# Attention and feed-forward on one core: a pair's last 64 token rows are turned in another PSUM bank, and the sums' 1e-9 moves to ScalarE

**Trace summary.** How to read it: one execution, slowest core, us unless ns; L and a number is a source line. 1 busy time by engine, 2 the same in 40 slices (tenths; PEclk the granted TensorE clock), 3 DMA queues, 4 the chain that set the end, 5 groups by cost and what they waited for, 6 DMA issues and landing times.

```text
span 912.5 us, 14494 instructions
## 1 busy us (share of the span) xinstructions
PE 816.5 (89%) x5104; PEld 733.1 (80%) x5104; DVE 434.9 (48%) x775; ACT 307.7 (34%) x688; POOL 219.3 (24%) x145
## 2 busy tenths in 40 slices
PE   0089989999998994699999999999999999999976
PEld 0076766777666672699999999999999999999976
DVE  5566676666667663452353144313522542243243
ACT  1265555655555551332321231112112211311222
POOL 4383777667765500000000000000000000000000
PEclk9999999999999997799999999999999999999989
DMA  7896877888778723530200120011002100200000
GB/s 245 237 198 147 189 169 170 213 195 186 175 176 193 160 48 120 163 116 1 70 1 1 38 68 1 1 58 47 1 1 65 41 1 18 64 1 1 23 14 34
DMA packets 69961, 83.18 MB, mean 91 GB/s; under 512 B 13088, under 2 KB 52256, under 8 KB 69920
## 3 DMA queue, kind: packets, MB, share of 16 engines
q1 hardware_dynamic: 69920, 82.61, 35.5%
HBM read 44.84 MB, written 9.44 MB: 59 GB/s over the span
## 4 chain that ended last, share of the span: by engine, by line
PE 55%; DMA 3%; DVE 2%; issue 1%; ACT 0%; POOL 0%; SPq 0%; DVEq 0%; ACTq 0%
PE ps_y L808 7%; PE ps_y L806 7%; PE ps_y L807 7%; PE ps_h L806 7%; PE ps_h L808 7%; PE ps_h L807 7%; PE ps_ring L806 4%; PE ps_ring L808 3%; PE ps_ring L807 3%; DMA x_tok<-x_scratch 3%; PE ps_ring L818 1%; DVE spare L962 1%; PE ps_y L828 1%; DVE x_lo L947 0%; DVE spare L968 0%
## 5 line engine op out<-in xcount | busy, mean ns | idle before, releaser
L941 DVE SCALAR_TENSOR_TENSOR h_lo<-ps_h,h_hi 128x384 fp32r<-128x384 f32 x96 | 53.5, 557 | 293.8 <-ACT h_hi L884 293.8
L547 DVE TENSOR_REDUCE neg_max<-ps_scores 128x1 f32<-128x576 f32 (+1 forms) x160 | 120.4, 753 | 89.2 <-PE ps_scores L384 87.7
L884 ACT ACTIVATE h_hi<-ps_h 128x384 fp32r<-128x384 f32 x96 | 47.2, 492 | 321.4 <-PE ps_h L808 321.4
L474 ACT ACTIVATE probs<-ps_scores,neg_max 128x576 f32<-128x576 f32 (+1 forms) x160 | 118.5, 741 | 109.6 <-DVE neg_max L547 87.7
L383 PE MATMUL ps_scores<-qk 128*128 128x288 f32 (+1 forms) x320 | 105.7, 345 | 47.0 <-DMA qk<-parts 31.9
L806 PE MATMUL ps_h<-normed_hi,w_hi 128*128 128x384 f32 x384 | 129.7, 338 | 1.4 <-DVE normed_lo L936 1.4
L806 PE MATMUL ps_y<-h_hi,w_hi 128*128 128x384 f32 x384 | 129.8, 338 | 0.0
L808 PE MATMUL ps_h<-normed_hi,w_lo 128*128 128x384 f32 x384 | 129.1, 336 | 0.0
L807 PE MATMUL ps_h<-normed_lo,w_hi 128*128 128x384 f32 x384 | 129.0, 336 | 0.0
L808 PE MATMUL ps_y<-h_hi,w_lo 128*128 128x384 f32 x384 | 128.4, 334 | 0.0
L807 PE MATMUL ps_y<-h_lo,w_hi 128*128 128x384 f32 x384 | 128.4, 334 | 0.0
(11 more groups left out here) (87 smaller groups left out, 1280.4 us busy)
## 6 DMA issues: line engine op xcount, KB each, us to landing
raw<-in_qk SPq DMA_DIRECT2D x16, 576.0 KB, 4.2
swapped<-in_qk SPq DMA_DIRECT2D x64, 144.0 KB, 4.9
qk<-parts SPq DMA_DIRECT2D x32, 256.0 KB, 5.5
x_tok<-x_scratch SPq DMA_DIRECT2D x32, 256.0 KB, 3.1
qk<-parts SPq DMA_DIRECT2D x16, 432.0 KB, 6.1
qk<-parts SPq DMA_DIRECT2D x48, 144.0 KB, 5.8
qk<-parts SPq DMA_DIRECT2D x16, 288.0 KB, 6.8
out_dram<-spare SPq DMA_DIRECT2D x24, 192.0 KB, 1.9
```

Of the source, the lines that this page charges most:

```text
L474: act.activation(p[0:rows, h, :].rearrange("p (c n) -> p c n", c=2), ps_scores[h][0:rows, :, 0:NC], ACT.Exp, bias=neg_max[0:rows, par, t, ...
L547: dve.tensor_reduce(neg_max[0:rows, par, t, h:h + 1], ps_scores[h][0:rows, :, 0:NC], AX.XY, ALU.max, negate=True).then_inc(max_ready, 1)
L884: act.activation(h_hi[:, f % 2, :], ps_h[f % 2][:, 0:CH], ACT.Relu).then_inc(h_hi_ready, 1)
L941: dve.scalar_tensor_tensor(out=h_lo[:, f % 2, :], in0=ps_h[f % 2][:, 0:CH], scalar=0.0, in1=h_hi[:, f % 2, :].bitcast(F32), op0=ALU.max, o ...
```

**Old kernel.**

| | us |
|---|---|
| median of 3 runs | 913.96 |
| lowest, highest | 911.12, 914.16 |
| profiled execution, its own time | 914.28 |
| span in its trace | 912.5 |
| busy: PE, VectorE, ScalarE, POOL | 816.5, 434.9, 307.7, 219.3 |

**Reference program.**

```python
scores = scale * np.matmul(q_rot, k_rot.transpose(0, 1, 3, 2))
scores = scores - np.max(scores, axis=-1, keepdims=True)
attn = np.exp(scores)
attn = attn / (np.sum(attn, axis=-1, keepdims=True) + 1e-09)
return np.matmul(attn, v).astype(np.float32)
...
xn = (x - mu) / np.sqrt(var + 1e-06) * g_ln
ch = np.maximum(xn @ w_ch1, 0.0) @ w_ch2
return (x + ch).astype(np.float32)
...
val = x @ w_val
return (gate * val @ w_out).astype(np.float32)
```

**Change tried.**

- `ps_turn[2]`, the tails' bank, gets a second use: the last 64 tokens of a pair are turned into its columns 128 to 255 (`tail_tokens`), no longer into `ps_out`. The tails' own transposes use its columns 0 to 127.
- On TensorE the step ("last tokens", 1) stands right behind ("last tokens", 0), ahead of the scores of tile 4; it waits until the tails' tile 1 has been copied out. The tails' turn of tile 2 now waits until the 64 tokens have been read. The next values wait for the first multiply alone, since the second no longer reads `ps_out`.
- On VectorE ("last tokens", 1) stands right behind ("last tokens", 0) as well, ahead of head 1's copy of tile 2.
- ScalarE adds 1e-9 to the sums in a new step, ("last sums", 0), behind its first copy of `o_t` and ahead of the exp of tile 1, and writes a tile of its own (`safe_sums`). VectorE waits for that and takes the reciprocals.

```diff
--- before.py
+++ after.py
@@ -28,6 +28,7 @@
 UNITS = 2 * NQ
 GROUPS = 3 * NQ
 HEAD0, HEAD1, TAILS = 0, 1, 2
+TOKENS_AFTER = 2
 
 
 
@@ -46,13 +47,13 @@
     ("scores", 0, 2), ("last values", 1, 0), ("turn", HEAD0, 1),
     ("scores", 1, 2), ("turn", HEAD1, 1), ("turn", TAILS, 1),
     ("scores", 0, 3), ("last rest", 1, 0),
-    ("scores", 1, 3), ("turn", HEAD0, 2), ("last tokens", 0, 0),
+    ("scores", 1, 3), ("turn", HEAD0, 2), ("last tokens", 0, 0), ("last tokens", 1, 0),
     ("scores", 0, 4), ("turn", HEAD1, 2), ("turn", TAILS, 2),
-    ("scores", 1, 4), ("last tokens", 1, 0), ("turn", HEAD0, 3),
+    ("scores", 1, 4), ("turn", HEAD0, 3),
 ]
 ACT_ORDER = [
     ("exps", 0, 0), ("last turn", HEAD0, 4),
-    ("exps", 1, 0), ("last out", 0, 0),
+    ("exps", 1, 0), ("last out", 0, 0), ("last sums", 0, 0),
     ("exps", 0, 1), ("turn", HEAD0, 0),
     ("exps", 1, 1),
     ("exps", 0, 2), ("turn", HEAD0, 1),
@@ -70,8 +71,8 @@
     ("scores", 0, 2), ("turn", TAILS, 0),
     ("scores", 1, 2), ("turn", HEAD1, 1),
     ("scores", 0, 3), ("turn", TAILS, 1),
-    ("scores", 1, 3), ("last tokens", 0, 0), ("turn", HEAD1, 2),
-    ("scores", 0, 4), ("turn", TAILS, 2), ("last tokens", 1, 0),
+    ("scores", 1, 3), ("last tokens", 0, 0), ("last tokens", 1, 0), ("turn", HEAD1, 2),
+    ("scores", 0, 4), ("turn", TAILS, 2),
     ("scores", 1, 4),
 ]
 
@@ -192,12 +193,14 @@
                    x_tok_both[:, :, :, :].rearrange("p a t n -> p (a t n)")[:, 0:SLAB]]
         neg_max = sb("neg_max", [P, 2, NQ, 2])
         sums = sb("sums", [P, 2, NQ, 2])
+        safe_sums = sb("safe_sums", [P, NQ, 2])
         inv = sb("inv", [P, NQ, 2])
         o_t = sb("o_t", [P, S])
 
         ps_scores = [psum(f"ps_scores{h}", [P, 2, 512]) for h in range(2)]
         ps_turn = [psum(f"ps_turn{g}", [P, 512]) for g in range(3)]
         ps_out = psum("ps_out", [P, 512])
+        tail_tokens = ps_turn[TAILS][0:TAIL, P:2 * P]
 
         tables_loaded = sem("tables_loaded")
         ident_loaded = sem("ident_loaded")
@@ -222,7 +225,8 @@
         head1_ready = sem("head1_ready")
         out_ready = sem("out_ready")
         out_copied = sem("attn_out_copied")
-        inv_step = sem("inv_step")
+        sums_ready = sem("sums_ready")
+        inv_ready = sem("inv_ready")
         tokens_turned = sem("tokens_turned")
         tokens_ready = sem("tokens_ready")
         stored = [sem(f"stored{n}") for n in range(2)]
@@ -393,6 +397,8 @@
                     at_least(pe, head0_ready, NQ * pair + t)
                 else:
                     at_least(pe, head1_ready, 2 * NQ * pair + 2 * t + g - 2)
+                if g == TAILS and t == TOKENS_AFTER:
+                    at_least(pe, tokens_ready, 2 * pair)
                 apart(pe, passed)
                 if g == TAILS:
                     last = pe.transpose(ps_turn[g][:, 0:rows], p[0:rows, FULL * P:FULL * P + 2 * TAIL], ident[0:rows, 0:rows])
@@ -411,7 +417,7 @@
                     pe.wait_ge(head1_ready, 2 * NQ * pair + 2 * tiles)
                     if c == 0:
                         pe.wait_ge(v_loaded[par], V_LOADS * (j + 1))
-                        at_least(pe, tokens_ready, 2 * pair)
+                        at_least(pe, tokens_ready, 2 * pair - 1)
                     else:
                         pe.wait_ge(out_copied, 2 * pair + 1)
                 for n in range(2, FULL + 1) if rest else range(2):
@@ -423,16 +429,18 @@
                 if rest:
                     last.then_inc(out_ready, 1)
 
-            def tokens(pair, n):
+            def tokens(pair, n, more):
+
 
                 pe.wait_ge(out_copied, 2 * pair + 2)
-                at_least(pe, tokens_ready, 2 * pair + n)
+                if n == 1:
+                    at_least(pe, head1_ready, 2 * NQ * (pair + 1) + (2 * TOKENS_AFTER if more else 0))
                 apart(pe, passed)
                 if n == 0:
                     for t in range(FULL):
                         last = pe.transpose(ps_out[:, t * P:(t + 1) * P], o_t[:, t * P:(t + 1) * P], ident[:, :])
                 else:
-                    last = pe.transpose(ps_out[0:TAIL, 0:P], o_t[:, FULL * P:S], ident[:, :])
+                    last = pe.transpose(tail_tokens, o_t[:, FULL * P:S], ident[:, :])
                 last.then_inc(tokens_turned, 1)
 
             def walk(steps, pair, j, par):
@@ -450,7 +458,7 @@
                     elif kind == "last rest":
                         values(before, jb, pb, x, rest=True)
                     elif kind == "last tokens":
-                        tokens(before, x)
+                        tokens(before, x, not isinstance(pair, int) or pair < PAIRS)
 
             walk(first(PE_ORDER), 0, 0, 0)
             walk(PE_ORDER, 1, 0, 1)
@@ -485,6 +493,11 @@
                 act.wait_ge(out_ready, 2 * pair + c + 1)
                 at_least(act, tokens_turned, 2 * pair)
                 act.copy(o_t[:, c * NC:(c + 1) * NC], ps_out[:, 0:NC]).then_inc(out_copied, 1)
+
+            def guard_sums(pair, par):
+                act.wait_ge(probs_ready, UNITS * (pair + 1))
+                at_least(act, inv_ready, pair)
+                act.activation(safe_sums[:, :, :], sums[:, par, :, :], ACT.Copy, bias=1e-9).then_inc(sums_ready, 1)
 
             def walk(steps, pair, j, par):
                 for kind, x, y in steps:
@@ -496,6 +509,8 @@
                         keep_head0(pair - 1, y)
                     elif kind == "last out":
                         copy_out(pair - 1, x)
+                    elif kind == "last sums":
+                        guard_sums(pair - 1, 1 - par)
 
             act.wait_ge(g_loaded, 16)
             for n, (_, hi, _, k) in enumerate(slabs):
@@ -559,12 +574,10 @@
             def tokens(pair, j, par, n):
                 if n == 0:
 
-                    dve.wait_ge(probs_ready, UNITS * (pair + 1))
+                    dve.wait_ge(sums_ready, pair + 1)
                     at_least(dve, tokens_ready, 2 * pair)
-                    dve.tensor_scalar(inv[:, :, :], sums[:, par, :, :], 1e-9, None, ALU.add).then_inc(inv_step, 1)
-                    dve.wait_ge(inv_step, 2 * pair + 1)
-                    dve.reciprocal(inv[:, :, :], inv[:, :, :]).then_inc(inv_step, 1)
-                    dve.wait_ge(inv_step, 2 * pair + 2)
+                    dve.reciprocal(inv[:, :, :], safe_sums[:, :, :]).then_inc(inv_ready, 1)
+                    dve.wait_ge(inv_ready, pair + 1)
 
                     at_least(dve, stored[par], 32 * j)
                 dve.wait_ge(tokens_turned, 2 * pair + n + 1)
@@ -574,7 +587,7 @@
                                       inv[:, 0:FULL, :].unsqueeze(3).broadcast_to([P, FULL, 2, D]), ALU.mult).then_inc(tokens_ready, 1)
                 else:
                     dve.tensor_tensor(x_tok[par][0:TAIL, FULL, :].rearrange("p (h d) -> p h d", h=2),
-                                      ps_out[0:TAIL, 0:P].rearrange("p (h d) -> p h d", h=2),
+                                      tail_tokens.rearrange("p (h d) -> p h d", h=2),
                                       inv[0:TAIL, FULL, :].unsqueeze(2).broadcast_to([TAIL, 2, D]), ALU.mult).then_inc(tokens_ready, 1)
 
             def walk(steps, pair, j, par):
```

**Predicted.** Attention's pair period was taken as 17.85 us plus L564's wait for POOL. Shorter periods 14.8 us, plus 0.2 at the end, less 0.5 for ScalarE, gave 14.5 saved: 899.5 us, range 896 to 906.

**Effect.** Faster: a run takes 1.2% less time than it did.

The changed kernel takes 900.92 us (median of 4 runs, 898.47 to 901.22) beside 912.54 for the kernel before: a ratio of 0.9875, with a 95% interval of 0.9853 to 0.9896. That is 9.5 to 13.4 us gained. The forecast was 899.5, faster, with a range of 896 to 906. Its profiled execution took 900.93 us, 13.35 less than the one of before.

A forecast was written before the change was run, and what follows sets the result against it.

The forecast's parts named there:

- L564 waits for POOL: In attention, VectorE's 1e-9 addition waits for POOL; a pair's period is 17.85 us plus its duration, 13.8 us in all.
- rival A: VectorE's reciprocal waits for POOL in L564's place: 1 us gained, 913; chance 0.07.
- POOL's undelayed 2.62 us: POOL's L355, begun under the reciprocal, records 2.62 us against neighbour L353's 2.66; taken as evidence that the reciprocal does not wait.
- ScalarE's instruction: The 1e-9 addition ahead of an exp takes 0.2 us, hidden in DVE's maximum; at most 1.4 us, 0.5 charged.
- Rival D: The new activation makes ScalarE load its table and the next exp load it back: 2.57 us a pair, 936; chance 0.02.
- Of VectorE's 0.20, 0.07 arrives in a pair: VectorE's queue up to the values moves 0.20 us earlier, but PE lets only 0.07 through: period 17.94.
- the free pair's 18.01: Period of the pair before the change in which L564 took only 0.16 us, after POOL's last work.
- VectorE stops being what the values wait for: VectorE's queue would allow the value matmuls at 324.67; PE's own path sets them about 0.13 us later, at 324.80.
- Rival B: PE's new wait at the tails' turn costs more than counted: another 0.5 us a pair gives 906.5; chance 0.09 for 904.5 to 909.4.
- The end of attention: The tail's store follows the main one by some 0.45 us instead of 0.69: 0.2 us gained once.
- The sum: 14.8 us from 14 periods of 17.94, plus 0.2 at the end, less 0.5 for ScalarE: 14.5 us gained.
- rival C: Faster pairs run into the loads; a period held at 18.5 would give 907; chance 0.03, counted with rival B's range.

The follow-up runs named there:

- the first experiment: Against the kernel before, only the 1e-9 addition moves to ScalarE; the 64 tokens are still turned in ps_out: 899.25 us, ratio 0.9844.

**Why the prediction was right, and where its terms were off.**

- *L564 waits for POOL, and each microsecond of it is one of the kernel.* Shown: its removal alone brings the gain, an extra instruction of its kind takes it away, one that reads PSUM does not.
- *The reciprocal does not wait (rival A, 0.07).* Shown. The inference from POOL's undelayed 2.62 us held.
- *ScalarE's instruction: 0.2, hidden, no table load.* It takes 0.22 and moves no exp; without it the time is the same. The 0.5 us charged to it were not spent. Rival D did not occur.
- *Of VectorE's 0.20, 0.07 arrives in a pair.* This was the mis-sized term, and its sign was wrong: against the free pair's 18.01 the changed kernel has 18.07, 0.06 more and not 0.07 less. Over 14 periods that is 1.8 us. The prediction let VectorE's whole queue move up by 0.20 and had L554 end 2.75 behind the reciprocal (324.53). It overlooked that the copy of head 1's tile 2 stands in that queue and needs TensorE's turn, which left it 0.06 (the first experiment). It also said of the moved transpose that none was added, but it now stands ahead of that turn and delays it by 0.11. Together 0.05 lost, near the 0.06 measured. Against the kernel with the addition alone the move costs 0.10 a pair.
- *VectorE stops being what the values wait for; PE takes over.* True in half of the pairs at most. The tails' copy ends 2.81 or 2.82 behind the reciprocal, and with PE's wait taken away the values still start 0.23 or 0.34 after it in most pairs, where the prediction counted 0.14. What makes up that stretch was not tested; in the code `values` checks two more counters behind the one for this copy and none behind the one for L576, which it waited for before. PE's own path was reckoned at 3.02 us from the reciprocal to the values and took 3.20 in the pair shown, 3.15 to 3.20 in most. The turn of the tails starts 0.15 behind the multiply (forecast 0.10), from it through the four scores it is 0.72 and not 0.63, and 0.04 lie in the other steps. Rival B, in which this wait is dearer than counted, thus came in a mild form.
- *The end of attention: 0.2 gained.* The second store follows 0.50 behind the first and no longer 0.69, but 0.09 arrived.
- *The sum.* Forecast 14.5 us: 14.8 in the periods, 0.2 at the end, less 0.5. Measured in the two traces 13.4: 13.05 in the periods, some 0.1 at the end, 0.3 by chance in the feed-forward. By the medians it is 11.6. That 900.92 lies only 1.4 above the forecast is in part luck: the forecast started from a median of 913.96, and the kernel before now stands at 912.54.
- *The loads hold 18 us a pair (rival C).* They do in the changed kernel. In two of the kernels that store the 64 tokens late, the one without the addition and the one with the addition alone and the early reciprocal, single pairs waited 0.3 to 0.6 us.

The median moved less than the sum of the two traces says, 11.6 us, since the first trace of before lay 1.7 above the later median. Over all fourteen traces the feed-forward, which is the same in all, took 554.7 to 558.3 us. With L564 come the waits and the clock on top: in the same group the kernel before ran from 909.62 to 917.61 (13 runs), the changed one from 899.15 to 904.09 (6 runs). So there is a common scatter, and most likely one of L564's own.

What stays open: whether the kernels at 898 us (the scores ahead of the tails' turn, with or without the early reciprocal) beat the changed one. Their periods are 0.07 shorter, 1 us in all, and their medians 2 to 3 lower, but the intervals overlap. No kernel was tried in which head 1's turn of tile 2 comes earlier on TensorE, or in which the values don't wait for the tails' copy that late. Why the clock falls after some idle times and not after longer ones stays open too.

**What to carry to other kernels.**

Look in the groups by line for a small instruction with a large mean, and set its end beside the other engines' rows: a wait of this kind is recorded as duration, not as idle time, so no chain of waits names it. Where POOL works on SBUF with long instructions, let VectorE's small operation be one that did not wait here (the reciprocal, or one that reads PSUM), or give it to ScalarE. Before counting what a faster engine gains, look for the next instruction in its queue that needs another engine, and at the slack there: here 0.06 of 0.20 us. And when a step is moved past a wait, count what TensorE had to do during that wait: the same stall costs more when nothing is issued ahead of it.

**What the runs showed of the hardware.**

- A VectorE tensor_scalar or two-input tensor_tensor of ten columns in SBUF that begins during a POOL tensor_tensor of 1152 columns in SBUF lasts until that ends, up to 2.63 us for work of 0.16; the same tensor_scalar from PSUM took 0.17 in all 16 cases, the reciprocal 0.20 to 0.22 whether POOL ran or not.
- TensorE's granted clock fell from 2.4 to 1.2 GHz, for some 3 us, in the middle of a busy stretch after it had idled 2.31 to 2.34 us, and eight matmuls took 2.19 us for 1.19. It fell after an idle time of 1.60 in the second trace of before, and not after 1.92 in the first. With the extra tensor_scalar it did not fall around an idle time of 2.50 (1.00 from 172 to 178 us), and it did around one of 2.70, already while TensorE was idle (0.82 from 211 to 212, 0.50 after that):

```profile
171.66 0.30 PE L405 MATMUL ps_turn<-ident,probs 128*128 128x128 f32 x1 [2.50 <-DVE x_tok_both L591]
...
212.24 0.45 PE L405 MATMUL ps_turn<-ident,probs 128*128 128x128 f32 x1 [2.70 <-DVE x_tok_both L591]
```

The idle time right before is thus not all that decides it.
